# Moving the overflow flag and the maximum's subtraction ahead of a branch, an earlier placement step, and dummy products in TensorE's waits

### What does this kernel compute?

```python
# 1. linear attention over r, k, v (4 batches, 8 heads, 768 steps, head size 48)
y[:, :, t] = einsum('bhd,bhde->bhe', rt, state + cur)
state = w * state + einsum('bhd,bhe->bhde', kt, vt)
# x = y as [3072, 384]

# 2. top-1 mixture of experts on the tokens with x @ w_skip > 0
logits = xc @ w_gate                      # 8 experts
e_idx = argmax(logits, axis=1)
y[mask] = gate_w[mask, None] * (relu(xc[mask] @ w1[e]) @ w2[e])
out[do_compute] = xc + y

# 3. soft mixture: 32 slots, softmax over the tokens and over the slots
logits = x @ phi
d = exp(logits - logits.max(0)); d /= d.sum(0) + 1e-09
slot_input = d.T @ x                      # then 8 small experts on the slots
c = exp(logits - logits.max(1)); c /= c.sum(1) + 1e-09
return c @ slot_out
```

### What does the change do?

VectorE: the placement of the third group (tiles 12-17) runs in iteration 22 right after the scaling of the next tile, no longer at that iteration's end. In the last group `count` runs before `weigh`; `spill` and `mask` are replaced by the three operations that `Lm` needs, and the two others (`mneg`, `ovg` of the last group) go into the branch. The flag is computed right after `masked`, ahead of the two maximum reductions. The subtraction of the maximum stands before VectorE reads the flag and branches, and is repeated inside the branch; `lm_ready` is still signalled after the branch. TensorE: the product of the totals comes before the last two logit transposes; `warm_up(1)` is added around `pair_T`, and the warm-ups further on go from 2, 2, 5 to 5, 3, 3. ScalarE's wait is inside its branch only.

```diff
--- before.py
+++ after.py
@@ -828,6 +828,7 @@
                         nc.scalar.activation(xT[0][:, :, :], bank[0][:, 0:DM].rearrange("p (k t) -> p k t", t=P),
                                              ACT.Copy).then_inc(ov_xT, 1)
                 act.wait_ge(ov_w_in, 32 * (E + 1))
+                act.wait_ge(dsub_ready, 5)
 
             for i in range(2):
                 act.wait_ge(dsub_ready, i + 1)
@@ -1080,6 +1081,9 @@
                                     upper[:, :].unsqueeze(1).to_broadcast([P, NP, C]), ALU.mult).then_inc(am_ready, 1)
                 if t + 1 < NT:
                     scale_r(t + 1)
+                if t == GROUPS[IN_LOOP - 1][1] + 4:
+                    place(IN_LOOP - 1)
+                    spill(IN_LOOP - 1)
                 if t % NC + 1 < NC:
                     state(t)
                 if t >= 1:
@@ -1106,9 +1110,6 @@
                         piece(q)
                 if t == GROUPS[IN_LOOP - 1][1] + 3:
                     weigh(IN_LOOP - 1)
-                if t == GROUPS[IN_LOOP - 1][1] + 4:
-                    place(IN_LOOP - 1)
-                    spill(IN_LOOP - 1)
             choose(IN_LOOP)
             one_hot(IN_LOOP)
             add_own(NT - 1)
@@ -1121,16 +1122,22 @@
             mask(IN_LOOP)
             choose(IN_LOOP + 1)
             one_hot(IN_LOOP + 1)
+            count(IN_LOOP + 1)
             weigh(IN_LOOP + 1)
             place(IN_LOOP + 1)
-            spill(IN_LOOP + 1)
-            mask(IN_LOOP + 1)
-
+            lo, hi = GROUPS[IN_LOOP + 1]
+            n = hi - lo
+            link(V.tensor_tensor(g_at[:, 0:n], g_row[:, 0:n], g_far[:, 0:n], ALU.subtract))
+            dve.wait_ge(lg_ready, hi)
+            link(V.tensor_scalar(g_out[:, 0:n], g_at[:, 0:n], float(E * T1), FAR, ALU.is_lt, ALU.mult))
+            link(V.tensor_tensor(Lm[:, lo:hi, :], xt[:, lo:hi, LC:W], g_out[:, 0:n].unsqueeze(2).to_broadcast([P, n, NSL]),
+                                 ALU.add))
             V.sem_inc(masked, 1)
+            dve.wait_ge(total_mm, 1)
+            link(V.tensor_reduce(most[:, :], p_tot, AX, ALU.max))
+            V.tensor_single_scalar(ov_flag[:, :], most[:, :], float(T1), ALU.is_gt).then_inc(flag_ready, 1)
 
             for i in range(2):
-                if i == 1:
-                    count(IN_LOOP + 1)
                 dve.wait_ge(lmT_mm, i + 1)
                 n = (4, G4 - 4)[i] * P
                 last = V.tensor_reduce(m2[:, i:i + 1], bank[2 + i][:, 0:n], AX, ALU.max)
@@ -1138,15 +1145,25 @@
             link(V.tensor_tensor(M["0"][:, :], m2[:, 0:1], m2[:, 1:2], ALU.max))
             V.tensor_scalar(ssb[:, 0:P], ident[:, :], M["0"][:, 0:1], None, ALU.mult).then_inc(m0_ready, 1)
 
-            dve.wait_ge(total_mm, 1)
-            link(V.tensor_reduce(most[:, :], p_tot, AX, ALU.max))
-            V.tensor_single_scalar(ov_flag[:, :], most[:, :], float(T1), ALU.is_gt).then_inc(flag_ready, 1)
-
+            def less_max():
+                for i in range(2):
+                    tiles = slice(i * NT // 2, (i + 1) * NT // 2)
+                    V.tensor_tensor(dd[:, tiles, :].rearrange("p (g j) s -> p g (j s)", j=4),
+                                    Lm[:, tiles, :].rearrange("p (g j) s -> p g (j s)", j=4),
+                                    bank[4][:, 0:P].unsqueeze(1).to_broadcast([P, G4 // 2, P]), ALU.subtract).then_inc(dsub_ready, 1)
+
+            dve.wait_ge(mb_mm, 1)
+            less_max()
             dve.wait_ge(flag_ready, 1)
             overflow = dve.value_load(ov_flag[0:1, 0:1], min_val=0, max_val=1)
             with dve.If(overflow > 0):
                 wait_rows_out(dve)
-                dve.wait_ge(mb_mm, 1)
+                dve.wait_ge(dsub_ready, 2)
+                lo, hi = GROUPS[-1]
+                n = hi - lo
+                V.tensor_copy(mneg[:, lo:hi], g_out[:, 0:n])
+                V.scalar_tensor_tensor(ovg[:, lo:hi], g_pos[:, 0:n], float(T1), xt[:, lo:hi, GC], ALU.is_ge, ALU.mult).then_inc(dsub_ready, 1)
+                dve.wait_ge(dsub_ready, 3)
                 with dve.Fori(0, E) as e:
                     with dve.Fori(0, NT) as t:
                         it = e * NT + t
@@ -1179,15 +1196,8 @@
                 V.tensor_scalar(ssb[:, 0:P], ident[:, :], M["0"][:, 0:1], None, ALU.mult).then_inc(ov_y, 1)
                 dve.wait_ge(ov_l_mm, E * NT + 1)
                 dve.wait_ge(ov_w_in, 32 * (E + 1))
+                less_max()
             V.sem_inc(lm_ready, 1)
-
-
-            dve.wait_ge(mb_mm, 1)
-            for i in range(2):
-                tiles = slice(i * NT // 2, (i + 1) * NT // 2)
-                V.tensor_tensor(dd[:, tiles, :].rearrange("p (g j) s -> p g (j s)", j=4),
-                                Lm[:, tiles, :].rearrange("p (g j) s -> p g (j s)", j=4),
-                                bank[4][:, 0:P].unsqueeze(1).to_broadcast([P, G4 // 2, P]), ALU.subtract).then_inc(dsub_ready, 1)
 
 
             def low(out, x, hi):
@@ -1491,7 +1501,9 @@
             x_T(NT - 2)
             x_T(NT - 1)
             gate_pair(LAST)
+            warm_up(1, p_b)
             pair_T(LAST)
+            warm_up(1, p_b)
             pe.wait_ge(masked, 1)
             pe.wait_ge(lg_ready, NT)
             logit_tiles(range(4)).then_inc(lmT_mm, 1)
@@ -1513,15 +1525,15 @@
             def spread_max():
                 return T.matmul(bank[4][:, 0:P], ones[:, :], ssb[:, 0:P], start=True, stop=True)
 
-            warm_up(2, p_b)
+            pe.wait_ge(cum_ready, len(GROUPS))
+            T.matmul(p_tot, ones[:, :], tot[len(GROUPS) % 2][:, :], start=True, stop=True).then_inc(total_mm, 1)
+            warm_up(5, p_b)
             pe.wait_ge(masked, 2)
             logit_tiles(range(4, G4)).then_inc(lmT_mm, 1)
-            pe.wait_ge(cum_ready, len(GROUPS))
-            T.matmul(p_tot, ones[:, :], tot[len(GROUPS) % 2][:, :], start=True, stop=True).then_inc(total_mm, 1)
-            warm_up(2, p_b)
+            warm_up(3, p_b)
             pe.wait_ge(m0_ready, 1)
             spread_max().then_inc(mb_mm, 1)
-            warm_up(5, p_b)
+            warm_up(3, p_b)
 
             pe.wait_ge(flag_ready, 1)
             overflow = pe.value_load(ov_flag[0:1, 0:1], min_val=0, max_val=1)
```

### What did one profiled run look like?

The page is one execution under the profiler, slowest core; times in us unless marked ns, Lnnn a source line. Parts: engine busy times, 40 slices in busy tenths (PEclk is TensorE's granted clock), DMA queues, the critical chain, the costliest instruction groups (busy, mean ns, idle before and its releaser), DMA issues.

```text
span 365.6 us, 9491 instructions
## 1 busy us (share of the span) xinstructions
PE 339.5 (93%) x3859; PEld 290.9 (80%) x3859; DVE 231.0 (63%) x519; ACT 159.7 (44%) x350; POOL 116.2 (32%) x139
## 2 busy tenths in 40 slices
PE   5899999999999999599999999999999999899870
PEld 5788888888888887469999999999999999644350
DVE  6686678677877788866474747474767571424170
ACT  1255455535544764126555554545464540112160
POOL 2787465558846954710010202010101011200000
PEclk9999999999999999889999999999999999999995
DMA  7799999889755711269989585464527459999468
GB/s 133 143 220 261 274 285 250 218 179 244 152 115 108 160 24 34 80 186 343 392 325 318 195 326 201 138 203 150 197 67 268 134 200 348 394 391 389 146 217 302
DMA packets 109645, 79.62 MB, mean 218 GB/s; under 512 B 78894, under 2 KB 102719, under 8 KB 109600
## 3 DMA queue, kind: packets, MB, share of 16 engines
q1 hardware_dynamic: 103744, 72.62, 66.1%
q10 hardware_dynamic: 3808, 3.67, 3.5%
q0 software_dynamic: 2048, 2.70, 2.1%
HBM read 68.15 MB, written 13.51 MB: 223 GB/s over the span
## 4 chain that ended last, share of the span: by engine, by line
PE 81%; DVE 7%; DMA 6%; issue 2%; ACT 0%; POOL 0%; SPq 0%; DVEq 0%; POOLq 0%; ACTq 0%
PE bank L1641 18%; PE bank L1682 18%; PE bank L1439 7%; PE bank L1470 6%; DMA home<-in_moe_w_dram 5%; PE bank L1479 3%; PE bank L1463 3%; PE bank L1367 3%; PE bank L1377 3%; PE bank L1399 3%; PE bank L1358 2%; PE bank L1388 2%; PE bank L1580 2%; DVE home L1332 2%; DVE am L1079 1%
## 5 line engine op out<-in xcount | busy, mean ns | idle before, releaser
L685 POOL DMA_INDIRECT slot_logits<-Lg,idu x16 | 15.3, 958 | 145.0 <-DVE Lg L1221 109.1
L1641 PE MATMUL bank<-xgTp_low,w1p_high 128*128 128x224 f32 x192 | 53.8, 280 | 0.5 <-issue 0.5
L1682 PE MATMUL bank<-hTp_high,w2p_low 128*128 128x224 f32 x192 | 53.3, 278 | 0.0
L1682 PE MATMUL bank<-hTp_low,w2p_high 128*128 128x224 f32 x192 | 52.7, 274 | 0.0
L1641 PE MATMUL bank<-xgTp_high,w1p_high 128*128 128x224 f32 x192 | 52.6, 274 | 0.0
L1641 PE MATMUL bank<-xgTp_high,w1p_low 128*128 128x224 f32 x192 | 52.6, 274 | 0.0
L1682 PE MATMUL bank<-hTp_high,w2p_high 128*128 128x224 f32 x192 | 52.5, 273 | 0.0
L1195 DVE TENSOR_TENSOR w2p_low<-w2s,w2p_high 128x1536 fp32r<-128x1536 f32 x16 | 28.1, 1754 | 31.8 <-ACT w2p_high L746 31.8
L1079 DVE TENSOR_TENSOR am<-bank,upper 128x512 f32<-128x512 f32 x48 | 30.9, 686 | 21.5 <-PE bank L1439 21.3
L1641 PEld LDWEIGHTS bank<-xgTp_low,w1p_high 128*128 128x128 f32 x192 | 36.8, 192 | 0.7 <-issue 0.7
L1682 PEld LDWEIGHTS bank<-hTp_high,w2p_low 128*128 128x128 f32 x192 | 36.8, 192 | 0.6 <-issue 0.6
(11 more groups left out here) (226 smaller groups left out, 699.0 us busy)
## 6 DMA issues: line engine op xcount, KB each, us to landing
w1s<-in_moe_w_dram SPq DMA_DIRECT2D x8, 1536.0 KB, 6.7
w2s<-in_moe_w_dram SPq DMA_DIRECT2D x8, 1536.0 KB, 6.9
home<-in_moe_w_dram SPq DMA_DIRECT2D x5, 1536.0 KB, 14.9
rin<-in_r_dram SPq DMA_DIRECT2D x48, 96.0 KB, 3.4
kin<-in_k_dram SPq DMA_DIRECT2D x24, 192.0 KB, 3.9
vin<-in_v_dram SPq DMA_DIRECT2D x24, 192.0 KB, 3.6
out_dram<-home SPq DMA_DIRECT2D x11, 384.0 KB, 4.6
w1s<-in_moe_w_dram SPq DMA_DIRECT2D x6, 512.0 KB, 5.6
```

The source lines that it names most:

```text
L685: g.indirect_dma_start(out=l_d, out_offset=bass.IndirectOffsetOnAxis(ap=idu[e % 2][j][0:n, :], axis=0), in_=Lg[0:n, j, e, :], in_offset=No ...
L1641: last = T.matmul(bank[2 + f // 2][:, (f % 2) * T1:(f % 2 + 1) * T1], w1p[part_w][:, kk, f * P:(f + 1) * P], xgTp[part_x][:, kk, :], start ...
L1682: last = T.matmul(out_y, w2p[part_w][:, f, kk * P:(kk + 1) * P], hTp[part_h][:, f, :], start=(f == 0 and i == 0), stop=(f == NF - 1 and i ...
```

### How long did it take before?

| | |
|---|---|
| median of 3 runs | 367.74 us (367.47 to 369.94) |
| profiled execution, its own time | 367.45 us |
| its span in the profile | 365.6 us |
| mean granted TensorE clock | 0.978 of full speed |

### Did it help?

About level: a run takes 0.44% less time than it did.

The changed kernel takes 366.19 us (364.97 to 367.62, 10 runs) against 367.75 us of the kernel before measured beside it: ratio 0.9956, 95% interval 0.9940 to 0.9971, so 1.6 us less, give or take 0.6. The traced execution took 367.09 us, with a span of 365.2 us. That is only 0.4 us shorter than the traced execution of the kernel before and 0.9 us longer than the changed kernel's own median, so this one trace understates the gain.

A forecast was written before the change was run, and what follows sets the result against it. The prediction took the S0 products and the scatters with the xg load as ending together; about 0.6 us gained on both, off 367.74, gave 367.1 us, range 366.2 to 368.2.

The forecast's parts named there:

- the worth of the dummy products and of the clock behind them: TensorE ahead of S0: dummies may keep the clock up, worth a few tenths, but S0 would then wait for xg.
- the S0 path and the scatter path bound the stage together: Before expert 0's first transpose: S0 ends at 162.58, the xg wait at 162.51; shortening only one gives almost nothing.
- the fourth group's numbers cap the scatters' gain at 0.6 us: Last twelve scatters: start 2.4 us earlier, but the seventh needs numbers written by 147.64, so the gain shrinks to 0.6 us.
- it would land near 161.9: Load of expert 0's rows (xg): with the scatters' 0.6 us gain, it lands near 161.9 us.
- S0 starts 0.7 us sooner: TensorE's S0 products: start about 0.7 us sooner, near 157.7, and end near 161.9 us.
- The gap between the spread product and the subtraction: VectorE, subtraction ahead of the branch: the gap of 0.94 us falls to about 0.1.
- The 0.2 us allowed for a later maximum: VectorE: the flag's two small operations stand before the maximum's reductions, making the maximum 0.2 us later.
- the 1.4: TensorE before S0: six dummy products take about 1.4 us, ending near 157.7, where ten took 2.34.
- placing sooner might delay iteration 22: State update and row sums delayed 0.9 us; with VectorE's late branch, some 0.8 us more than is won, 368.5 us.

The follow-up runs named there:

- the second trace: The changed kernel, unaltered, measured and traced again beside the other experiments: 366.02 us, ratio 0.9960 to the kernel before.

### Why was the prediction wrong?

The prediction said 367.1 us with a range of 366.2 to 368.2, by a sum of 0.6 us gained on each of two paths that end together: the S0 products, which sum the 24 tiles into the slots, and the scatters with the load of expert 0's rows behind them. The measured time is 366.19 us, 1.6 us less than before. The step that failed is the worth of the dummy products and of the clock behind them. The prediction called it a few tenths, hidden behind the wait for the rows, and left it out of its sum; it measured 1.0 us.

**The main cause.** Three things were moved, and most of the gain needs two of them: the earlier placement and the new counts of dummy products. S0 starts 0.8 to 1.25 us sooner in the two traces of the changed kernel (157.63 and 157.18 for 158.43), because VectorE subtracts the maximum ahead of its branch, with the flag computed early, and because TensorE, back at its upper clock level by then, has fewer dummies in front of it. The rows of expert 0 are loaded 0.5 us sooner (0.7 in the second trace), because the third group's scatters start 2.4 us sooner and leave no backlog. With the early placement taken back the kernel took 368.03 us and with the old dummy counts 367.20. With the subtraction alone put back behind the branch it took 366.92; its interval overlaps that of the changed kernel, so that part is clear in the trace and not in the time. The early placement alone gave 367.68 and the new dummy counts alone 368.31. All this is against 367.60 before (367.75 in the first comparison) and 366.02 to 366.19 with everything. No run has VectorE's new order without the two others.

**That the S0 path and the scatter path bound the stage together: right in substance, with one misread row.** Before, the profile named the rows' load as what the transposes' weight load had waited for 0.63 us. But that load was issued at 158.64 and landed 3.3 us later, near 161.9, and the transposes began at 162.51. With those rows loaded 2.7 us sooner in the kernel before, the transposes started at 162.60 all the same and the time was 367.54 us, so it was S0, with the rows about 0.6 us ahead of it. That shortening one path gives nothing held in both directions (367.68 us with the early placement alone, 368.03 with everything but it). In the changed kernel the rows do end the stage: with them early it took 365.12 us and its transposes moved from 161.81 or 162.36 to 161.00.

**That the fourth group's numbers cap the scatters' gain at 0.6 us: right.** The last scatter began at 155.02 instead of 155.51, after a pause of 2.25 us for these numbers, and the load went out 0.5 us sooner. That it would land near 161.9 did not hold: in the first trace it took 4.2 us and landed at 162.35, in the second 3.8 us and landed near 161.8. GpSimd's row in the first trace ended at 156.00 and the load that waits for the landing was issued at 157.76. The Trainium skill, in "Perfetto Trace Analysis", section "DMA Instruction — SWDGE (GPSIMD)", says that such a row ends when the descriptors are written and not when the data has moved; the trace agrees, with 1.76 us between the two.

**That S0 starts 0.7 us sooner: too small.** The gap between the spread product and the subtraction fell from 0.94 to 0.04 us, as forecast. The 0.2 us allowed for a later maximum were wrong in sign in the first trace: the spread product ended at 155.98 for 156.32, since TensorE no longer stood behind dummies at the lower clock. In the second trace it ended at 156.43. The six dummies behind it took 0.83 us, not the 1.4 that were worked out from the rate at the lower level. S0 came 1.25 us sooner in the first trace and 0.8 in the second. By the first trace, with the rows as the limit, this moved the transposes by only 0.15 us.

**That the clock is worth "a few tenths" and hidden behind the rows: this step failed.** With only the old dummy counts in the changed kernel, the ratio to before went from 0.9960 to 0.9988, which is 1.0 us. Without the new counts the other moves bring 0.4 us, near the 0.6 that the sum gave them; the term that was left out makes the rest. The prediction priced the clock by one trace of the kernel before, in which the clock happened to be back at 158.6, just after S0 began (4.15 us). With the same TensorE instructions and only the placement moved, a trace shows it back at 160.4 and S0 taking 5.01 us. With the new counts the clock was at its upper level by 155.9 us in all six traces, ahead of S0. Where a long wait was left in front of S0 or of the rows, the clock fell in the work behind it: 1.96 us of idle time were followed by an S0 of 5.78 us (new dummy counts alone), 1.98 us by 72 first products of expert 0 in 9.32 us for 8.27 (everything but the early placement). The Trainium skill, in "TensorE: Matmul & The Clock Gate", section "HAM oscillation — how this bites in real kernels", describes a kernel whose waits for data lower TensorE's clock so that the products after them run slowly; these two traces agree, with 1.6 and 1.5 us lost to it (5.78 less 4.15; 9.32 less 8.27, and 1.24 less 0.81 for the transposes). The 1.0 us is shown by the times; how it divides between the clock and the ten slow dummies that hold S0 back is not.

**That placing sooner might delay iteration 22: it did not.** The state update came 0.4 us later relative to the iteration's start (138.25, against 137.66 in a trace that runs 0.19 us ahead), but the next iteration's mask started right behind TensorE's product in both.

**What stays open.** The mean granted clock was taken of each timed execution. Of the 61 of the kernel before that were timed beside the experiments, 22 have 0.976 or less and took 368.2 us at the median; the other 39 have 0.978 to 0.980 and took 367.2. The one traced execution at 0.976, the early placement alone, is the one whose S0 took 5.01 us; the two at 0.978 and 0.979 with the same instructions on TensorE took 4.15 and 4.14. So it is likely, though argued from these three traces, that over a third of the executions pay about 1.0 us to a clock that comes back late. That raises the median of the kernel before by 0.4 us, from 367.2 to 367.6. No execution of the changed kernel is below 0.982. Of the 1.1 us that then remain, the traces show 0.5: the first product of expert 0 stands at 163.84 and 163.94 in the two traces with the spared S0 (before; before with early rows), and at 163.69 and 163.14 in the two of the changed kernel. About 0.6 us stay open. From there to the first product of the soft experts every trace takes 156.2 to 156.3 us, but for the one whose first expert ran at the lower clock. The stretch behind it, up to the first product of the last soft expert, takes 19.2 to 20.1 us, with a wait for a weight load in some traces and with no relation to the change that can be seen.

### What carries over to other kernels?

When two paths meet at one wait, a change to either alone measures as nothing, so undo the parts one by one from the finished change, and do not only add them one by one to the old kernel. Price a wait of TensorE with the clock behind it: in two traces here 2 us of idle time cost another 1.5 us in the products that followed, more than most moves in this stage could win. Compute a branch's flag as early as its data allows, and put the operation that the other engines wait for ahead of the read of it.

### What did the runs show of the hardware?

Dummy products are not good by themselves. The same counts took 1.0 us off when the work behind them had been moved forward (ratio 0.9988 to 0.9960) and added 0.8 us (ratio 1.0021, interval 1.0001 to 1.0040) when it had not; in the trace of that kernel they ran out 1.96 us before S0. The moment at which the clock comes back differs between executions of the same instructions on TensorE (158.6, 158.7 and 160.4 us in three traces), so that one trace does not price it. And a releaser that the profile names in front of a weight load can be wrong where the engine was busy with products: 0.63 us stood there with "DMA xg" before, although the load had landed near 161.9, and with "issue" once the rows were long there.
